# Value products of attention moved behind the next tile's scores, layers' products on three PSUM banks

## The edit

- Product banks: pieces from number 4 on, stages 2 and 3 rotate over `M[0]`, `M[1]`, `M[2]`. Their waits on TensorE are changed to suit: gate products of piece p wait for `h_ready` of p - 2, value products for `silu_ready` of p - 1, in stage 3 block u waits for relu of u - 3, in stage 2 the fourth block for the low part of the first.
- `out_bank` gives `M[3]` for tiles from 4 on, and `pv` of tile 4 waits for `h_ready` of the early pieces.
- `pv` of a tile whose next tile follows in the same chunk moves from step 10 to step 16, the step at which the next tile's scores are issued, directly behind them. Squares go to step 16, their sum to 17, the scaling to 20. The last tile of a chunk, and tile 5, the last of the first batch, keep 10 and 11.
- Scores wait for `xg_ready` only for tile 4.

```diff
-    FREE = 2 * (EARLY % 2)
-    I_AT, N_AT, WINDOW_AT, T_AT, PV_AT = (3, 5), (3, 3, 5, 5), 8, (5, 5, 7, 7), 10
-    SQ_AT, XG_AT, RED_AT = 10, 11, 11
+    I_AT, N_AT, WINDOW_AT, T_AT, PV_AT = (3, 5), (3, 3, 5, 5), 8, (5, 5, 7, 7), (10, 16)
+    SQ_AT, XG_AT, RED_AT = (10, 16), (11, 20), (11, 17)
...
+        def values_at(c, s, steps):
+            alone, joined = steps
+            return [TILES * (c + 1) + i for i, base in enumerate(BASES[c])
+                    if s - base == (joined if i + 1 < TILES and TILES * (c + 1) + i + 1 != PER_B else alone)]
...
-            return M[3] if tau == 1 else O
+            return M[3] if tau == 1 or tau >= TILES else O
+        def up_bank(p, half):
+            return M[2 * (p % 2) + half] if p < EARLY else M[(2 * p + half + 1) % 3]
+        def down_bank(o):
+            return M[o % 3]
+        def wide_bank(u):
+            return M[(u + 1) % 3]
...
-                after(pe, xg_ready, PER_B * b)
+                after(pe, pT_odd, 2 * PER_B * b)
...
+                if tau == TILES:
+                    pe.wait_ge(h_ready, EARLY)
...
-                    after(pe, silu_ready, p - 1)
+                    if p < EARLY:
+                        after(pe, silu_ready, p - 1)
+                    else:
+                        pe.wait_ge(h_ready, p - 1)
...
-                    after(pe, h_ready, p - 1)
+                    if p < EARLY:
+                        after(pe, h_ready, p - 1)
+                    else:
+                        pe.wait_ge(silu_ready, p)
...
-                    pe.wait_ge(xg_ready, tau)
+                    if tau == TILES:
+                        pe.wait_ge(xg_ready, tau)
...
                     scores(tau, 0, SC)
                     scores(tau, 1, (PT, O))
+                for tau in values_at(c, s, PV_AT):
+                    pv(tau, range(NPAIR))
...
-                for tau in at_step(c, s, PV_AT):
-                    pv(tau, range(NPAIR))
...
-                            pe.wait_ge(h_ready, EARLY + F1 * (c + 1) - (o < 2))
+                            pe.wait_ge(h_ready, EARLY + F1 * (c + 1) - (o == 0))
+                        if kt == 0 and o == KC - 1:
+                            pe.wait_ge(x2_lo_ready, KC * c + 1)
...
-                        pe.wait_ge(x2_lo_ready, KC * c + max(kc, u) + 1)
-                    if u >= 4 and kc == 0:
-                        pe.wait_ge(relu_ready, F2 * c + u - 3)
+                        pe.wait_ge(x2_lo_ready, KC * c + max(kc, u + 1) + 1)
+                    if u >= 3 and kc == 0:
+                        pe.wait_ge(relu_ready, F2 * c + u - 2)
...
-                for tau in at_step(c, s, SQ_AT):
+                for tau in values_at(c, s, SQ_AT):
                     square_x(tau)
-                for tau in at_step(c, s, XG_AT):
+                for tau in values_at(c, s, XG_AT):
                     scale_g(tau)
...
-                for tau in at_step(c, s, RED_AT):
+                for tau in values_at(c, s, RED_AT):
                     sum_squares(tau)
```

More of the change, by code:

```diff
@@ L373, in gate_val_quarter @@
                 if r == 2:
-                    after(pe, h_ready, p - 1)
+                    if p < EARLY:
+                        after(pe, h_ready, p - 1)
+                    else:
+                        pe.wait_ge(silu_ready, p)
                 for kc in range(2 * (r % 2), 2 * (r % 2) + 2):
                     blk = KC * (r // 2) + kc
-                    last = product(M[2 * (p % 2) + r // 2][:, cols], w_hi[at][:, blk, :], w_lo[at][:, blk, :],
+                    last = product(up_bank(p, r // 2)[:, cols], w_hi[at][:, blk, :], w_lo[at][:, blk, :],
                                    x_hi[c % 2][:, kc, cols], x_lo[c % 2][:, kc, cols], kc == 0, kc == KC - 1)
@@ L432, in stage2 @@
                         if kt == 0:
-                            pe.wait_ge(h_ready, EARLY + F1 * (c + 1) - (o < 2))
+                            pe.wait_ge(h_ready, EARLY + F1 * (c + 1) - (o == 0))
+                        if kt == 0 and o == KC - 1:
+                            pe.wait_ge(x2_lo_ready, KC * c + 1)
                         if o == 0:
                             pe.wait_ge(h_lo_ready, EARLY + F1 * c + kt + 1)
-                        last = product(M[(o + FREE) % 4][:, :], w_hi[n % RING][:, kb, :], w_lo[n % RING][:, kb, :],
+                        last = product(down_bank(o)[:, :], w_hi[n % RING][:, kb, :], w_lo[n % RING][:, kb, :],
                                        hid_hi[:, kt, :], hid_lo[:, kt, :], kt == 0, kt == F1 - 1)
@@ L448, in stage3 @@
                     if u < 2:
-                        pe.wait_ge(x2_lo_ready, KC * c + max(kc, u) + 1)
-                    if u >= 4 and kc == 0:
-                        pe.wait_ge(relu_ready, F2 * c + u - 3)
-                    last = product(M[(u + FREE) % 4][:, :], w_hi[n % RING][:, KC * (u % 2) + kc, :],
+                        pe.wait_ge(x2_lo_ready, KC * c + max(kc, u + 1) + 1)
+                    if u >= 3 and kc == 0:
+                        pe.wait_ge(relu_ready, F2 * c + u - 2)
+                    last = product(wide_bank(u)[:, :], w_hi[n % RING][:, KC * (u % 2) + kc, :],
                                    w_lo[n % RING][:, KC * (u % 2) + kc, :],
@@ L635, in tanh_gate @@
                     act.wait_ge(stored[p % 4], 16 * ((p - EARLY) // F1))
-                act.activation(elem[p % 4][:, cols], M[2 * (p % 2)][:, cols], ACT.Tanh, scale=0.5).then_inc(tanh_ready, 1)
+                act.activation(elem[p % 4][:, cols], up_bank(p, 0)[:, cols], ACT.Tanh, scale=0.5).then_inc(tanh_ready, 1)
             def h_high(piece):
@@ L644, in x2_high @@
                 act.wait_ge(x2_acc, KC * c + o + 1)
-                act.activation(x_hi[c % 2][:, o, :], M[(o + FREE) % 4][:, :], ACT.Copy).then_inc(x2_hi_ready, 1)
+                act.activation(x_hi[c % 2][:, o, :], down_bank(o)[:, :], ACT.Copy).then_inc(x2_hi_ready, 1)
             def relu(c, u):
@@ L651, in relu @@
                     act.wait_ge(h_lo_ready, EARLY + F1 * (c + 1))
-                act.activation(elem[u % 4][:, :], M[(u + FREE) % 4][:, :], ACT.Relu).then_inc(relu_ready, 1)
+                act.activation(elem[u % 4][:, :], wide_bank(u)[:, :], ACT.Relu).then_inc(relu_ready, 1)
             def g_high(c, u):
@@ L851, in silu @@
                 dve.wait_ge(tanh_ready, p + 1)
-                dve.scalar_tensor_tensor(out=e, in0=e, scalar=1.0, in1=M[2 * (p % 2)][:, cols], op0=ALU.add,
+                dve.scalar_tensor_tensor(out=e, in0=e, scalar=1.0, in1=up_bank(p, 0)[:, cols], op0=ALU.add,
                                          op1=ALU.mult).then_inc(silu_ready, 1)
@@ L859, in times_value @@
                 dve.wait_ge(val_ready, p + 1)
-                dve.scalar_tensor_tensor(out=e, in0=e, scalar=0.5, in1=M[2 * (p % 2) + 1][:, cols], op0=ALU.mult,
+                dve.scalar_tensor_tensor(out=e, in0=e, scalar=0.5, in1=up_bank(p, 1)[:, cols], op0=ALU.mult,
                                          op1=ALU.mult).then_inc(h_ready, 1)
@@ L870, in x2_low @@
                 dve.wait_ge(x2_hi_ready, KC * c + o + 1)
-                dve.tensor_tensor(x_lo[c % 2][:, o, :], M[(o + FREE) % 4][:, :], x_hi[c % 2][:, o, :].bitcast(F32),
+                dve.tensor_tensor(x_lo[c % 2][:, o, :], down_bank(o)[:, :], x_hi[c % 2][:, o, :].bitcast(F32),
                                   ALU.subtract).then_inc(x2_lo_ready, 1)
```

## The program it belongs to

```
scores_l = scale * q @ k.T             masked to |i - j| < 16
scores_s = scale * q @ k_sum.T + log(32)     k_sum: max over blocks of 32 keys
a        = softmax([scores_l, scores_s])
x        = a @ [v, v_sum]              v_sum: mean over blocks of 32
xn       = x / rms(x) * rms_g
h        = silu(xn @ w_gate) * (xn @ w_val)      512 -> 1536
x2       = h @ w_out                             1536 -> 512
out      = (s * relu(x2 @ w_in)**2 + b) @ w_out2 512 -> 2048 -> 512
```

## Baseline

| | us |
|---|---|
| median of 3 runs | 646.79 (646.78 to 646.82) |
| the profiled execution | 646.78 |
| its span in the trace | 645.0 |

### Profiler output for the unedited kernel

How to read it: one execution, slowest core, us unless ns; L and a number is a source line. 1 busy time by engine, 2 the same in 40 slices (tenths; PEclk the granted TensorE clock), 3 DMA queues, 4 the chain that set the end, 5 groups by cost and what they waited for, 6 DMA issues and landing times.

```text
span 645.0 us, 8995 instructions
## 1 busy us (share of the span) xinstructions
PE 636.6 (99%) x3336; PEld 525.0 (81%) x3336; DVE 380.6 (59%) x673; ACT 205.8 (32%) x508; POOL 181.7 (28%) x248
## 2 busy tenths in 40 slices
PE   8899999999999999999999999999999999999998
PEld 5689888888888888888888888888888888888886
DVE  7988687636677323767675567822466653477510
ACT  4864346332344002443534134300122210244100
POOL 5843440544211111423414321111211122211110
PEclk9999999999999999999999999999999999999999
DMA  9762623244133425232123323243332233232201
GB/s 304 247 191 73 205 82 89 74 125 122 74 99 98 131 98 168 100 100 87 50 74 96 124 96 95 75 160 98 130 98 84 72 106 132 65 99 98 99 0 66
DMA packets 29851, 70.71 MB, mean 110 GB/s; under 512 B 8176, under 2 KB 10864, under 8 KB 29808
## 3 DMA queue, kind: packets, MB, share of 16 engines
q1 hardware_dynamic: 28368, 67.52, 32.8%
q10 hardware_dynamic: 1440, 2.62, 1.1%
HBM read 66.98 MB, written 3.15 MB: 109 GB/s over the span
## 4 chain that ended last, share of the span: by engine, by line
PE 95%; DVE 2%; POOL 1%; issue 1%; ACT 0%; DVEq 0%; POOLq 0%
PE mlp L360 23%; PE mlp L361 22%; PE mlp L362 22%; PE scores L477 3%; PE scores L478 3%; PE scores L476 3%; PE attn_out L478 2%; PE attn_out L477 2%; PE turns L477 2%; PE turns L478 2%; PE attn_out L476 2%; PE turns L476 2%; PE attn_out L335 1%; POOL probs L1063 1%; PE attn_out L338 1%; PE attn_out L356 1%
## 5 line engine op out<-in xcount | busy, mean ns | idle before, releaser
L1090 POOL TENSOR_SCALAR w_hi<-w_raw 128x1024 fp32r<-128x1024 f32 x108 | 118.9, 1102 | 337.7 <-PE mlp L362 249.3
L776 DVE TENSOR_TENSOR w_lo<-w_raw,w_hi 128x1024 fp32r<-128x1024 f32 x108 | 147.1, 1365 | 85.5 <-POOL w_hi L1090 85.5
L360 PE MATMUL mlp<-x_hi,w_hi 128*128 128x512 f32 (+1 forms) x512 | 195.7, 382 | 0.0
L361 PE MATMUL mlp<-x_lo,w_hi 128*128 128x512 f32 (+1 forms) x512 | 192.7, 376 | 0.0
L362 PE MATMUL mlp<-x_hi,w_lo 128*128 128x512 f32 (+1 forms) x512 | 192.5, 376 | 0.0
L360 PEld LDWEIGHTS mlp<-x_hi,w_hi 128*128 128x128 f32 x512 | 96.3, 188 | 19.2 <-issue 2.3
L362 PEld LDWEIGHTS mlp<-x_hi,w_lo 128*128 128x128 f32 x512 | 96.3, 188 | 17.8
L361 PEld LDWEIGHTS mlp<-x_lo,w_hi 128*128 128x128 f32 x512 | 96.4, 188 | 16.8
L1063 POOL TENSOR_SCALAR probs<-probs,row_inv 128x184 f32<-128x184 f32 x96 | 44.2, 477 | 75.4 <-DVE row_inv L816 75.4
L877 DVE SCALAR_TENSOR_TENSOR elem<-elem,s_col 128x512 f32<-128x512 f32 x48 | 43.5, 910 | 34.6 <-ACT elem L652 34.6
L360 PE MATMUL mlp<-hid_hi,w_hi 128*128 128x512 f32 x144 | 57.4, 399 | 0.0
(11 more groups left out here) (130 smaller groups left out, 804.0 us busy)
## 6 DMA issues: line engine op xcount, KB each, us to landing
w_raw<-in_w_up SPq DMA_DIRECT2D x60, 512.0 KB, 3.6
w_raw<-in_w_down SPq DMA_DIRECT2D x24, 512.0 KB, 3.5
w_raw<-in_w_down SPq DMA_DIRECT2D x24, 384.0 KB, 3.0
kT<-in_k_t SPq DMA_DIRECT2D x8, 400.0 KB, 5.6
qT<-in_q_t SPq DMA_DIRECT2D x12, 256.0 KB, 5.0
v_all<-in_v_t SPq DMA_DIRECT2D x8, 384.0 KB, 6.4
out<-elem ACTq DMA_DIRECT2D x10, 256.0 KB, 2.1
v_a<-in_v_win SPq DMA_DIRECT2D x12, 128.0 KB, 3.4
```

Source lines behind the costliest of these rows:

```text
L360: pe.matmul(acc, wh, hi, start=first, stop=False)
L361: pe.matmul(acc, wh, lo, start=False, stop=False)
L776: dve.tensor_tensor(w_lo[n % RING][:, :, :], w_raw[n % RING][:, :, :], w_hi[n % RING][:, :, :].bitcast(F32), ALU.subtract).then_inc(w_lo_r ...
L1090: pool.tensor_scalar(w_hi[n % RING][:, :, :], w_raw[n % RING][:, :, :], 1.0, 0.0, ALU.mult, ALU.add).then_inc(w_hi_ready, 1)
```

## A guess before measuring

TensorE's array pace was taken to bound the layers' stages, one 512-column product every 0.227 us. From 646.8, less 1.25 for five joined tiles, plus 0.30 for the stall, gives 645.8 us; range 645.3 to 647.1.

## Measured

New time over old: 0.9981, so close to no change.

| | us |
|---|---|
| before, median of 16 runs | 646.79 (646.21 to 647.10) |
| changed, median of 16 runs | 645.45 (645.11 to 646.14) |
| ratio | 0.9981, 95% interval 0.9974 to 0.9988 |

The kernel became 1.3 us faster, with 0.8 to 1.7 in the interval: right at the 0.2% that was called the bound of what can be told. The time lies in the forecast range. A time of 645.45 looks like rival 1 (no stall, 645.5), though, and it is not; the traces say so.

The account below looks back on a forecast made before the run.

Parts of the forecast that it names:

- rival 1: Value products of piece 8 don't wait for silu of piece 7, so nothing is lost there: 645.5 us, chance 0.12.
- Part 1: Values' product directly behind the next tile's scores, for five tiles: insertion 3.56 instead of 3.81 us, gain 0.25 each, 1.25 total.
- scores to values: Change of product kind inside the joined insertion on TensorE: forecast to take 0.25 us, from one row of the early part.
- Part 2 (a): Three product banks instead of four in the layers: the new waits on TensorE cost nothing, tightest room 0.7 us.
- (b): Stall at piece 8 once tile 4's values' product moves: value products wait for silu of piece 7, 0.30 us lost.
- (c): Moved squares, sum and scaling: cost nothing, covered by the step's six layers' products with some 0.2 us to spare.
- (d): SP's queue: later loads of values for tiles 6, 8, 10, 11 hold weight slots behind them, but nothing waits.
- 2: Rival: values' products behind scores drain as long as a return would, nothing saved: 647.1 with stall, 646.8 without; chance 0.12.
- 3: Rival: sum, or squares too, delay the transposes at three tiles: 1.8 or 3.6 us, 647.6 or 649.4; chance 0.10.
- 4: Rival: TensorE's clock drops to the lower level for one slice of 16.1 us: 16 us lost, 662; chance 0.01.

Follow-up runs that it names:

- the two kernels without the stall: Changed kernel with slot 5's low part moved behind silu of piece 7 (645.33 us), and changed kernel with tile 4's values' product kept at step 10 (645.63 us).
- banks only: Changed kernel with the three-bank rotation and changed waits kept, but every values' product back at step 10: 647.08 us, ratio 0.9997 to before.
- the longer sum: Changed kernel with three more additions of squares on VectorE ahead of each joined tile's sum: 647.43 us, ratio 1.0008 to before.
- a step later: Changed kernel with joined tiles' values' product at step 17 instead of 16, one step behind the next tile's scores: 647.39 us, ratio 1.0002 to before.
- the slot behind silu: Changed kernel with VectorE making the low part of weight slot 5 behind silu of piece 7 instead of ahead of it: 645.33 us, ratio 0.9970 to before.

## Review

### Why the prediction was right

**Part 1** held nearly to the figure: 3.57 us for the joined insertion against 3.56, and 0.26 instead of 0.25 per tile, shown by the two kernels without the stall (1.31 for five, 1.04 for four). The term that had no place in the layers' stages, scores to values, was taken from one row of the early part and came out as 0.26 instead of 0.25. The estimate from the pages of the Trainium skill (0.8 us in all, against 1.31 measured) was too low, as the rows had it.

**Part 2 (a)**, that the rotation itself costs nothing, is shown by the kernel with banks only. **(b)**, the stall that the move lays bare, is at the forecast place with the forecast releaser; the kernel that only reorders VectorE there takes it away. Its size was 0.34 to 0.39 instead of 0.30. The mis-sized terms are the late start and the restart: I counted 0.19 for the one and for the other the bare load, 0.11. The late start was 0.24, the load 0.11, and the next intervals, 0.235 to 0.24 instead of 0.227 (69.07 on), add a few hundredths that I had counted for insertions and left out here.

**(c)** The cover of the sum held, 0.27 us measured and 0.2 forecast, and the longer sum showed that behind it 0.35 and then 0.2 are to be used up before a transpose waits. One sentence was wrong: that the second transposes have 2.3 us or more everywhere. For tile 11 it was less already (before, its second scaling ends at 346.48 and the transposes' first load starts at 347.07), and a step later it bound. It cost nothing in the changed kernel.

**(d)** No wait of TensorE on a weight slot appears behind 60 us in any of the traces.

**The rivals.** 1 fell, though the time sits where it said: the stall is in both traces of the changed kernel. The missing 0.35 us isn't behind the prologue in either trace, and it didn't come again: in the second set of runs the changed kernel's median is 0.80 below that of before, not 1.34. 2 fell with the insertion of 3.57 us. 3 didn't come about; its point of decision was found by the longer sum, and its price is 0.6 per tile at 0.67 us of delay. 4: the granted clock is full in all slices of the changed kernel; what stalls there are, of 0.2 us, did nothing to it.

The sum came out at 0.95 against 0.92 and 0.97. So close a match is in part luck: the gain was 0.06 larger than forecast (1.31 for 1.25) and the stall 0.04 to 0.09 larger, and the two cancel. The 645.8 of the forecast is 0.35 above the measured median, within the scatter of whole times, and that scatter alone carried the result to the edge of 0.2%: an effect of 0.95 us is 0.15%.

### What to carry to other kernels

Where one engine runs at its pace from end to end, price an insertion by the distance from the last product ahead to a product well behind it, less the steady pace; what is above the pure work is what reordering can save, and here it fell only on neighbours of another tile shape. Before moving such a piece away, look which wait it had covered: for every wait that follows it, subtract its length from the slack. And measure an effect of 0.2% from a fixed event behind the prologue, not from the whole time.

### What was not expected of the hardware

The start of the program scatters by up to 1.5 us from trace to trace (first layers' product at 34.92 to 36.38) with the same instructions, while everything behind repeats within 0.05 us in the kernel traced twice. Two things in the first 9 us make most of it.

The first is the clock. TensorE begins with nine dummy products, whose starts are 0.43 us apart, and the next ones run faster from a moment on that differs. Before and after:

```profile
1.43 4.21 PE L356 MATMUL attn_out<-x_lo 128*128 128x512 f32 x9 [1.43 <-DVE x_lo L915]
...
6.49 1.78 PE L356 MATMUL attn_out<-x_lo 128*128 128x512 f32 x5
```

```profile
6.20 1.43 PE L375 MATMUL attn_out<-x_lo 128*128 128x512 f32 x5
```

The views print a granted clock of 1.00 for this stretch too, but the traces' records of it only begin at 7.29 us (before) and 5.84 us (changed), at full, and where there is no record the views count it as full. In all ten traces the pace of the 512-column products turns from 0.43 to 0.23 us with that first record, which lies between 4.68 and 7.49 us. 512 columns in 0.43 us are 1.2 per ns, the lower of the two clock levels (1.2 and 2.4 GHz). So TensorE worked at the lower level from its first product, at 1.43 us, until then; what sets the moment, these runs don't show. The record of before begins 1.45 us later than that of the changed kernel, not 0.7 as the expectation of its second trace had it.

The second is a transfer. In six of the ten traces TensorE then waits 0.33 to 0.94 us for the windows of the keys, which VectorE makes and which wait in turn for the keys' DMA. The longest, with the slot behind silu:

```profile
8.59 0.58 PE L328 MATMUL mlp<-k_win,qT 64*128 64x184 f32 x4 [0.94 <-DVE k_win L810]
```

These scores start at 7.55 us in the earliest trace and at 8.59 in the latest, the same two as for the first layers' product: 1.04 of the 1.46 us. The rest, up to 0.6, arises between there and 35 us and stays open.

Whole times show the clock too. Of the 59 executions of the kernel before that were timed beside the experiments, the eleven with a mean granted clock of 0.997 took 648.06 us or more, the other 48, at 0.999 or 1.000, at most 647.87.
